# New orders of the setup work on five engines, and the mix product moved into tile 0 of a fused attention and two-layer MLP kernel

### Which function is being tuned?

```python
kv_pool = kv.reshape(B, H // r, r, W // r, r, C).mean(axis=(2, 4))   # r = 4: 12288 positions -> 768 keys
k = v = kv_pool.reshape(B, -1, C) @ w_sr                             # C = 128
s = (q @ k.transpose(0, 2, 1)) / sqrt(C);  s = s - s.max(-1, keepdims=True)
a = exp(s);  a /= a.sum(-1, keepdims=True) + 1e-09
x = a @ v                                                            # 12288 tokens x 128
h = x @ moe_w_in                                                     # d_ff = 2048
y = (maximum(h, 0) + alpha * minimum(h, 0)) @ moe_w_out
h = y @ moe2_w_in
out = (h * (1 / (1 + exp(-1.702 * h)))) @ moe2_w_out                 # 12288 x 128, float32
```

### What was edited?

The pooling on VectorE runs through its 12 chunks without maxima between them, and the maxima of tile 0's scores follow. ScalarE and GpSimd prepare the first MLP's weights in another order, alternating up and down pieces, and ScalarE splits the second MLP's weights in later chunks. The scores of tile 1 are taken two blocks later. The 16 mix products leave the attention of tile 0 and go into its chunks 3 to 9; the split of the mix goes to chunk 12. The steps of tile 1's row maximum go to chunks 4, 5 and 6, and the inverse of tile 0's sums to chunk 8. On GpSimd the second MLP's low parts come behind `subtract_max(0)`. The number of products does not change.

```diff
--- before.py
+++ after.py
@@ -63,9 +63,12 @@
     MAX_AT = (11, 12, 13)
 
     FIRST_EXP_AT = {8: 0, 9: 1, 10: 2, 12: 3, 13: 4, 15: 5}
-    FIRST_SUMS_AT = 4
-
-    W2_HI_AT = {0: 0, 1: 1, 2: 2, 3: 3, 4: 4, 5: 5, 6: 6, 7: 7}
+    FIRST_MAX_AT = (4, 5, 6)
+    FIRST_SUMS_AT = 8
+    MIX_AT = {3: (0, 1, 2), 4: (3, 4, 5), 5: (6, 7), 6: (8, 9), 7: (10, 11), 8: (12, 13), 9: (14, 15)}
+    MIX_SPLIT_AT = 12
+
+    W2_HI_AT = {3: 0, 4: 1, 5: 2, 6: 3, 7: 4, 8: 5, 10: 6, 11: 7}
     WARM_UP = 18
     CAST_ON_ACT = (1, 3, 5, 7, 9, 11, 13, 15)
 
@@ -402,13 +405,12 @@
             nc.gpsimd.memset(warm[:], 0.0).then_inc(warm_made, 1)
             nc.gpsimd.memset(lines_max[:], 0.0).then_inc(lines_cleared, 1)
             nc.gpsimd.memset(lines_inv[:], 0.0).then_inc(lines_cleared, 1)
-            keys_values_lo(0)
             pool.wait_ge(q_hi_made, 1)
             nc.gpsimd.tensor_tensor(q0_lo[:], q0_raw[:], f32(q0_hi[:]), ALU.subtract).then_inc(q_split, 1)
-            keys_values_lo(1)
-            queries_lo(1)
-            for c in range(2, KC):
+            for c in range(KC):
                 keys_values_lo(c)
+                if c == 1:
+                    queries_lo(1)
             pool.wait_ge(pooled_made, KV_CHUNKS)
             pool.wait_ge(w_in[1], DMA)
             pool.wait_ge(alpha_in, DMA)
@@ -418,16 +420,20 @@
             for i in range(PIECES):
                 pool.wait_ge(down0_scaled, i + 1)
                 scale_rows(w_raw[1], one_less, w_raw[1], i).then_inc(down0_weighed, 1)
-            for i in range(PIECES):
-                first_up_lo(i)
-            for i in range(PIECES):
-                first_down_lo(i)
+            first_up_lo(0)
+            first_up_lo(1)
+            first_down_lo(0)
+            first_up_lo(2)
+            first_down_lo(1)
+            first_up_lo(3)
+            first_down_lo(2)
+            first_down_lo(3)
+            subtract_max(0)
             for i in range(PIECES):
                 second_up_lo(i)
+            queries_lo(2)
             for i in range(PIECES):
                 second_down_lo(i)
-            subtract_max(0)
-            queries_lo(2)
             sum_exponentials(0)
             with pool.Fori(1, TILES - 2) as t:
                 subtract_max(t)
@@ -472,7 +478,7 @@
 
             def max_to_sbuf():
                 act.wait_ge(max0_spread, 1)
-                nc.scalar.copy(max_row0[:], ps_y2[:]).then_inc(max_row0_made, 1)
+                nc.scalar.copy(max_row0[:], ps_x[:]).then_inc(max_row0_made, 1)
 
             def scores_to_sbuf(b, c):
 
@@ -542,6 +548,9 @@
                         exponentials_hi(t, exp_at[f])
                     if first(t) and f in W2_HI_AT:
                         second_hi(W2_HI_AT[f])
+                    if first(t) and f == MIX_SPLIT_AT:
+                        act.wait_ge(mix_mul, 1)
+                        nc.scalar.copy(mix_hi[:], mix_ps).then_inc(mix_hi_made, 1)
                 nc.scalar.activation(warm_out[:], warm[:], ACT.Gelu_apprx_sigmoid)
 
                 for f in range(CH):
@@ -561,35 +570,35 @@
                 nc.scalar.copy(out_sb[:], ps_y2[:]).then_inc(out_made, 1)
 
             nc.scalar.activation(warm_out[:], warm[:], ACT.Exp)
+            first_queries_hi(0)
             for c in range(KC):
-                if c < 2:
-                    first_queries_hi(c)
                 keys_values_hi(c)
                 if c == 1:
+                    first_queries_hi(1)
                     begin_max()
-                if c >= 2:
-                    scores_to_sbuf(0, c - 2)
-            first_up_hi(0)
+                if c >= 3:
+                    scores_to_sbuf(0, c - 3)
+            scores_to_sbuf(0, KC - 3)
             scores_to_sbuf(0, KC - 2)
-            first_up_hi(1)
-            first_up_hi(2)
             max_to_sbuf()
             for c in range(KC + 1):
                 if c < KC:
                     first_exponentials(c)
                 if c >= 1:
                     first_exponentials_hi(c - 1)
-                if c == KC - 2:
-                    first_up_hi(3)
-            for i in range(PIECES):
-                first_down_hi(i)
+                if c in (1, 3):
+                    first_up_hi(c // 2)
+            first_down_hi(0)
+            first_up_hi(2)
             attended_hi(0)
+            first_down_hi(1)
+            first_up_hi(3)
+            relu_hi(0, 0)
+            first_down_hi(2)
+            relu_hi(0, 1)
+            first_down_hi(3)
+            relu_hi(0, 2)
             scores_to_sbuf(0, KC - 1)
-            act.wait_ge(mix_mul, 1)
-            nc.scalar.copy(mix_hi[:], mix_ps).then_inc(mix_hi_made, 1)
-            for f in range(LAG):
-                relu_hi(0, f)
-                second_hi(W2_HI_AT[f])
             tile(0, True, True)
             with act.Fori(1, TILES - 2) as t:
                 tile(t, True, True)
@@ -736,8 +745,15 @@
             def tile(t, attend, score):
                 for f in range(LAG, CH):
                     relu_lo(t, f)
+                    if first(t) and f == LAG:
+                        chunk_max(0, KC - 1)
+                    if first(t) and f in FIRST_MAX_AT:
+                        token_max(0, FIRST_MAX_AT.index(f))
                     if first(t) and f == FIRST_SUMS_AT:
                         first_inverse()
+                    if first(t) and f == MIX_SPLIT_AT:
+                        dve.wait_ge(mix_hi_made, 1)
+                        nc.vector.tensor_tensor(mix_lo[:], mix_ps, f32(mix_hi[:]), ALU.subtract).then_inc(mix_split, 1)
                     if score and f == QUERIES_AT:
                         queries_hi(t + 1)
                     if attend and f in LO_AT:
@@ -760,21 +776,19 @@
                     for f in range(LAG):
                         relu_lo(t + 1, f)
 
-            first_max_at = {7: 1, 9: 2}
             for c in range(KV_CHUNKS):
                 dve.wait_ge(kv_in[c % KV_RING], DMA * (c // KV_RING + 1))
                 nc.vector.tensor_reduce(pooled[:, c * KV_KEYS:(c + 1) * KV_KEYS], kv_raw[:, c % KV_RING], AX.X,
                                         ALU.add).then_inc(pooled_made, 1)
-                if c in first_max_at:
-                    first_chunk_max(first_max_at[c])
                 if c == 2:
                     dve.wait_ge(alpha_in, DMA)
                     nc.vector.tensor_scalar(one_less[:], alpha_sb[:], -1.0, 1.0, ALU.mult, ALU.add).then_inc(alpha_made, 1)
-            first_chunk_max(KC - 3)
+            first_chunk_max(1)
             last_keys_lo()
-            first_chunk_max(KC - 2)
-            first_chunk_max(KC - 1)
+            for c in range(2, KC):
+                first_chunk_max(c)
             first_token_max()
+            chunk_max(0, 1)
             dve.wait_ge(max_row0_made, 1)
             for c in range(KC + 3):
                 if c >= 3:
@@ -782,23 +796,15 @@
                 if c < KC:
                     nc.vector.tensor_tensor(banks0[c], banks0[c], max_row0[:], ALU.subtract).then_inc(diff0_done, 1)
             dve.wait_ge(lines_cleared, 2)
-            chunk_max(0, 1)
             chunk_max(0, 2)
             attended_lo(0)
-            chunk_max(0, 3)
-            chunk_max(0, 4)
-
             dve.wait_ge(sums0_made, 1)
             first_sums_turned()
             relu_lo(0, 0)
-            chunk_max(0, 5)
-            dve.wait_ge(mix_hi_made, 1)
-            nc.vector.tensor_tensor(mix_lo[:], mix_ps, f32(mix_hi[:]), ALU.subtract).then_inc(mix_split, 1)
-            token_max(0, 0)
+            chunk_max(0, 3)
             relu_lo(0, 1)
-            token_max(0, 1)
+            chunk_max(0, 4)
             relu_lo(0, 2)
-            token_max(0, 2)
             tile(0, True, True)
             with dve.Fori(1, TILES - 2) as t:
                 tile(t, True, True)
@@ -866,7 +872,7 @@
 
             def mix(j):
                 if j == 0:
-                    pe.wait_ge(max_row0_made, 1)
+                    pe.wait_ge(scores_out, KC - 1)
                     pe.wait_ge(w_in[2], DMA)
                 if j % (CH // PIECES) == 0:
                     pe.wait_ge(down0_scaled, j // (CH // PIECES) + 1)
@@ -912,6 +918,10 @@
             def tile(t, attend_next, score):
                 for f in range(LAG, CH):
                     up(t, 0, f)
+                    for j in MIX_AT.get(f, ()) if first(t) else ():
+                        step = mix(j)
+                        if j == CH - 1:
+                            step.then_inc(mix_mul, 1)
                     down(t, 0, f - LAG)
                     if attend_next and f in ATTEND_AT:
                         attend(t, ATTEND_AT[f])
@@ -944,41 +954,32 @@
                 keys_values(c)
                 if c >= 1:
                     first_scores(c - 1)
-                if 1 <= c < KC - 1:
-                    scores(0, c - 1)
+                if c >= 3:
+                    scores(0, c - 3)
             first_scores(KC - 1)
-            scores(0, KC - 2)
+            scores(0, KC - 3)
 
```

(23 more changed lines are left out.)

### Where does the old version spend its time?

One profiled execution on the slowest core, in us unless ns is written; L12 is line 12 of the kernel. 1 busy time (PEld: TensorE's weight loads), 2 busy tenths in 40 slices (PEclk: granted clock), 3 DMA queues, 4 the chain that ended last, 5 costly groups with the idle time before them and its releaser, 6 DMA issues.

```text
span 1304.4 us, 19643 instructions
## 1 busy us (share of the span) xinstructions
PE 1284.8 (99%) x5642; PEld 1055.2 (81%) x5642; DVE 981.8 (75%) x1736; ACT 908.5 (70%) x1574; POOL 415.8 (32%) x323
## 2 busy tenths in 40 slices
PE   7899999999999999999999999999999999999998
PEld 5678888888888888888888888888888888888886
DVE  5886877867778778687786786877868777778765
ACT  3667777677777777677777766777767767776765
POOL 4945043152240431522405315134053151340400
PEclk8999999999999999999999999999999999999999
DMA  9000001000000000000100100000001000000000
GB/s 379 18 17 25 25 8 32 8 24 24 10 31 16 16 32 8 24 24 8 32 16 16 32 8 24 24 8 32 11 21 30 11 24 24 8 24 8 17 17 9
DMA packets 17935, 36.81 MB, mean 28 GB/s; under 512 B 3456, under 2 KB 3584, under 8 KB 17280
## 3 DMA queue, kind: packets, MB, share of 16 engines
q1 hardware_dynamic: 17632, 36.54, 8.4%
q10 hardware_dynamic: 288, 0.07, 0.0%
HBM read 30.22 MB, written 6.39 MB: 28 GB/s over the span
## 4 chain that ended last, share of the span: by engine, by line
PE 97%; DVE 1%; ACT 1%; DMA 1%; SPq 0%; POOL 0%; issue 0%
PE ps_y L811 14%; PE ps_y L815 14%; PE ps_y L812 14%; PE ps_h L815 13%; PE ps_h L811 13%; PE ps_h L812 13%; PE ps_x L811 2%; PE ps_x L815 2%; PE ps_x L812 2%; PE ps_s L811 2%; PE ps_s L815 2%; PE ps_s L812 2%; DMA q_raw<-qT 1%; PE ps_y L873 0%; DVE parts_max L639 0%; DVE g_lo L710 0%
## 5 line engine op out<-in xcount | busy, mean ns | idle before, releaser
L710 DVE SCALAR_TENSOR_TENSOR g_lo<-ps_h,g_hi 128x512 fp32r<-128x512 f32 x384 | 262.4, 689 | 191.1 <-ACT g_hi L516 185.9
L377 POOL TENSOR_TENSOR s_sb<-s_sb,max_sb 128x512 f32<-128x512 f32 x138 | 179.1, 1336 | 682.9 <-DMA max_sb<-max_row 682.9
L520 ACT ACTIVATE g_full<-ps_h 128x512 f32<-128x512 f32 x384 | 229.8, 599 | 189.4 <-PE ps_h L815 178.7
L516 ACT ACTIVATE g_hi<-ps_h 128x512 fp32r<-128x512 f32 x384 | 226.2, 596 | 151.9 <-PE ps_h L815 151.3
L815 PE MATMUL ps_y<-g_lo,down_hi 128*128 128x512 f32 x768 | 299.4, 390 | 2.7 <-DVE g_lo L710 2.7
L811 PE MATMUL ps_y<-g_hi,down_hi 128*128 128x512 f32 x768 | 299.3, 390 | 0.0
L812 PE MATMUL ps_y<-g_hi,down_lo 128*128 128x512 f32 x768 | 299.0, 389 | 0.0
L720 DVE TENSOR_TENSOR g_lo<-g_full,g_hi 128x512 fp32r<-128x512 f32 x384 | 263.0, 690 | 43.7 <-ACT g_hi L524 37.0
L815 PEld LDWEIGHTS ps_y<-g_lo,down_hi 128*128 128x128 f32 x768 | 144.3, 188 | 33.7 <-DVE g_lo L710 3.6
L389 POOL TENSOR_TENSOR exp_sum<-exp_sum,s_sb 128x512 f32<-128x512 f32 x92 | 140.2, 1524 | 90.4 <-ACT s_sb L497 89.5
L812 PEld LDWEIGHTS ps_y<-g_hi,down_lo 128*128 128x128 f32 x768 | 144.4, 188 | 30.1
(11 more groups left out here) (167 smaller groups left out, 1720.4 us busy)
## 6 DMA issues: line engine op xcount, KB each, us to landing
kv_raw<-kvT SPq DMA_DIRECT2D x12, 512.0 KB, 7.1
inv_sb<-inv_row SPq DMA_DIRECT2D x24, 256.0 KB, 3.2
outT<-out_sb SPq DMA_DIRECT2D x24, 256.0 KB, 2.0
q_raw<-qT SPq DMA_DIRECT2D x23, 256.0 KB, 2.7
max_sb<-max_row SPq DMA_DIRECT2D x23, 256.0 KB, 3.1
w_raw<-w_out SPq DMA_DIRECT2D x1, 1024.0 KB, 8.5
w_raw<-w_in SPq DMA_DIRECT2D x1, 1024.0 KB, 10.5
g_full<-w_in1T SPq DMA_DIRECT2D x1, 1024.0 KB, 12.5
```

The source lines that it names most:

```text
L377: nc.gpsimd.tensor_tensor(s_sb[:, c, :], s_sb[:, c, :], max_sb[:], ALU.subtract).then_inc(diff_done, 1)
L516: nc.scalar.activation(g_hi[:, f % RING, :], ps_h[:, f % RING, :], ACT.Relu).then_inc(act_done, 1)
L520: nc.scalar.activation(g_full[:, f % RING, :], ps_h[:, f % RING, :], ACT.Gelu_apprx_sigmoid).then_inc(act_done, 1)
L710: nc.vector.scalar_tensor_tensor(g_lo[:, f % RING, :], ps_h[:, f % RING, :], 0.0, f32(g_hi[:, f % RING, :]), ALU.max, ALU.subtract).then_i ...
```

### How long did it take before?

| what | value |
|---|---|
| time, median of 3 runs | 1304.22 us (1303.91 to 1305.03) |
| the profiled execution, its time and span | 1306.2 us, 1304.4 us |
| TensorE busy, matmuls | 1284.8 us, 99% |
| VectorE busy | 981.8 us, 75% |
| ScalarE busy | 908.5 us, 70% |
| GpSimd busy | 415.8 us, 32% |
| TensorE busy in 0 to 30 us, 30 to 45.5 us | 21.93 us, 12.95 us |
| TensorE busy in 45.5 to 62 us, 62 to 76 us | 12.88 us, 14.00 us |
| granted TensorE clock in these four stretches | 0.89, 1.00, 0.90, 1.00 of full speed |

### What happened to the run time?

About level: a run takes 0.15% more time than it did.

The changed kernel took 1307.31 us (median of 20 runs, 1306.53 to 1307.95) against 1304.32 us (1303.04 to 1306.80) for the kernel before: a ratio of 1.0015, with a 95% interval of 1.0009 to 1.0021. So it is slower by 0.15%; 1299.0 us had been forecast. The runs of the kernel before fall in two groups, near 1304.2 us (12 of the 20) and near 1306.4 us. Therefore the two medians are further apart (0.23%) than the ratio says. The trace of the kernel before is of the upper group (1306.2 us) and that of the changed kernel of an execution of 1307.88 us, so that the two spans, 1304.4 and 1306.1 us, differ by 1.7 us only.

The account below looks back on a forecast made before the run. TensorE bounds the kernel from about 62 us, so only earlier work, paced by VectorE in the setup, can move the end. The first half ends near 71 us: 1304.2 - 5.3 = 1298.9 us; predicted 1299.0 us, between 1296.3 and 1302.0 us.

Parts of the forecast that it names:

- The pooling runs through: VectorE in the setup: four reductions of 1.17 us from 16.54 us, ending near 21.2 us instead of 24.51 us.
- the maxima behind it: VectorE in the setup: five maxima in a row after the pooling, the last ending near 25 us instead of 28.91 us.
- The fourth chunk near 42 us: TensorE, tile 0: its fourth chunk begins near 42 us instead of 48.56 us, 6.5 us earlier.
- bring the first attended values another 1.3 us forward: Tile 0's attention: mix and sum passes leave the space between the products, so attended values come 1.3 us sooner.
- The row maximum near 51 us: Tile 1's row maximum: ready near 51 us instead of 56.51 us, with GpSimd mostly idle beside it.
- the first exponential near 57.5 us: Tile 1's first exponential: near 57.5 us instead of 62.46 us, TensorE standing 2 to 5 us before it.
- the mix cost twice what I had put down: TensorE, inside tile 0's chunks: the mix still costs 1.8 us.
- The second half follows unchanged: Tile 0's second half: takes the same time as before, after a first half ending near 71 us.
- the strongest way to 1306 us: Row maximum stays at 56 us, TensorE's clock lower, late sum delays tile 0's second half: 1306 us; slower 0.07, within 0.2% 0.10.

### Why was the prediction wrong?

I had forecast 5.3 us less than the kernel before, and the changed kernel took 3.0 us more (1307.31 against 1304.32 us). By the two traces the forecast missed by 7.0 us: 3.0 us because the first exponential of tile 1 came late, 3.3 us because the second half of tile 0 grew longer, and 0.7 us in small terms. The lead that reached the division of tile 0 was 1.92 us, and the second half, with GpSimd's low parts of the second layer's weights beside it, took 3.32 us longer: that turned the sign.

**The pooling runs through: right; the maxima behind it: 1.3 us late.** I said that the pooling would end near 21.2 us and the last maximum over tile 0's scores near 25 us. The pooling ended at 21.51 us, where it had ended at 24.51 us, and the maximum at 26.33 us, where it had ended at 28.91 us. Between the maxima VectorE stood 0.97 us for ScalarE's high part of the last keys, which my sum didn't have. (When VectorE stood for the second block's scores, four of the 12 pooling chunks were left, which are two key blocks, not four as I wrote; the sum counts four reductions and is right.)

**The fourth chunk near 42 us: this step failed first, by 2.8 us.** It began at 44.83 us. The maxima are 1.3 us of it. The other part is the attention: I had forecast that taking the mix and the sum passes out from between its products would bring the first attended values another 1.3 us forward, but from the last maximum to their copy it took 14.73 us instead of 14.19 us. The mix did leave, but the sum passes didn't: eight of them now stand ahead of the last attention product, where four stood before. With the mix put back, at the full clock, the stretch from the first attention product to that copy took 9.32 us against 8.26 us in the kernel before, so these four passes cost about 1 us. And the clock, which I had taken to be full, fell: TensorE stood 3.21 us before the first attention product, and 11 matmuls ran at the lower of the two levels of its clock, 1.2 instead of 2.4 GHz, 0.43 us from start to start instead of 0.23 us; the granted clock of 30 to 45.5 us was 0.78, where the kernel before had 1.00. With the mix put back between the attention products it was 1.00 again. The Trainium skill, "TensorE: Matmul & The Clock Gate", section "Part 1: The HAM clock gate (the "warmup" mystery)", says that the array's clock falls when it is idle; this trace agrees. The price varied: with the same order of TensorE's work the fourth chunk came at 44.63 us where GpSimd made the second low parts early, and at 43.56 us where they were left out, both at a granted clock of 0.89. With the mix put back it came at 45.00 us, since the products take the time that the clock gives.

**The row maximum near 51 us and the first exponential near 57.5 us: late by what they inherited.** They came at 53.88 and 60.46 us. From the fourth chunk to the row maximum I had 9.0 us and it took 9.05 us; from there to the exponential 6.5 and 6.58 us. That GpSimd would be idle beside the row maximum was right too: the three small copies fell from 2.56 us to 0.55 us. Some of this was luck, for the mix cost twice what I had put down, 3.7 us instead of 1.8 us: seven chunks took 13.26 us with it and 9.52 us with the mix put back. Ahead of the row maximum only 1.1 us of that counted (9.05 against 7.92 us), and behind it TensorE stood for the exponential in either order. The new places of the maximum and the mix use up the lead of TensorE: in the two kernels that leave out the second layer's low parts the fourth chunk begins at 43.56 us with the new orders and at 48.22 us with the old ones, and the first exponential at 58.95 and 59.08 us, so that a lead of 4.66 us shrinks to 0.13 us. From the first exponential to the division it took 13.93 us, and 13.85 us before: unchanged, as forecast.

**"The second half follows unchanged": this step failed, and it turned the sign.** From the division to the last gelu of tile 0 it took 31.39 us instead of 28.07 us, a loss of 3.32 us against the 1.92 us that were still left of the lead; their difference, 1.40 us, is the difference of the two traces at the table load. The cause of these 3.3 us is the new place of the second layer's low parts on GpSimd. They run from 67.52 to 81.42 us, with the queries' low part between them, push the sum of exponentials to 90.11 us (before: 79.43 us), stretch VectorE's casts from 0.43 to 1.5 us and its two-input subtractions from 0.69 to 1.7 us, and hold up the copies of the next scores. Which of the two ways, the stretching or the held copies, costs how much was not separated. With these low parts left out the second half took 27.26 us, and the changed kernel 1303.49 us instead of 1307.31 us. With them made ahead of the row maximum the second half took 26.54 us. With this order alone put into the kernel before, its second half took 32.46 us.

**The work has no free place in either order.** Put back ahead of the row maximum in the changed kernel, it freed the second half but brought the row maximum back to 56.30 us, and the kernel took 1306.37 us. The kernel before pays too: without the work it took 1301.52 us against 1304.60 us. So the work costs 3.1 us in its old place and 3.8 us in the new one. With 2.0 us left between the kernels when it is in neither, the new place by itself explains at most 1.0 us of the 3.0 us between them. Put alone into the kernel before it took the time to 1306.57 us, because it brought the first exponential about 3 us forward and lost more than that behind the division. I had named the sum of exponentials behind the second weights as part of the strongest way to 1306 us; the delay came, but the row maximum did not stay at 56 us, and what GpSimd's instructions do to VectorE's beside them was not in it.

**What the other orders cost.** With the low parts left out of both, the changed kernel is still 2.0 us slower (1303.49 against 1301.52 us). The traces show TensorE at a granted clock of 0.88 in 62 to 76 us behind its waits for the first exponential, where the other has 1.00, and the division at 73.69 us against 72.24 us. How this splits between the mix, the placing of the maxima and the sum passes was not separated; the mix put back into the attention changed the time by 0.2 us only (1307.09 us).

**What stays open.** Of the 3.0 us between the medians the two traces show 1.7 us. The rest is that the kernel before has executions near 1304.2 us, of which there is no trace, and that the traced execution of the changed kernel was 0.6 us above its median. What sets the two groups was not found.

### What carries over to other kernels?

When an engine is given work in another place, look at both neighbours of the new place: what it delays on its own engine, and which instructions of another engine run at the same time and are stretched by it, as VectorE's casts were here from 0.43 to 1.5 us. A lead in the setup is worth nothing unless it reaches the chain that ends last, here row maximum, trip through DRAM, subtraction and exponential; an early TensorE only stands in front of it, and may come back at the lower clock. A step that is pinned to a chunk moves at the pace of the chunk: with the mix in the chunks the row maximum came 9.05 us after the fourth chunk, without it 7.92 us. And read from the diff what stands between two products after the change, not only what leaves: the mix went out here, and four more sum passes came in.

### What did the runs show of the hardware?

- Three copies of 32x16 elements on VectorE took 0.55 us with GpSimd idle, and beside GpSimd's subtractions 2.56 us (kernel before), 3.16 us (changed kernel with the second layer's low parts made ahead of the row maximum) or 1.95 us (the same with the mix put back). That an instruction is small didn't protect it.
- GpSimd's own instructions took longer too: the two groups of four low parts took 6.40 and 5.84 us in the changed kernel, and 5.50 and 5.22 us where they were made ahead of the row maximum (1.60 us each at most, 1.31 us at least).
- A wait of TensorE of 3.0 to 3.8 us in front of the first exponential was followed by a granted clock of 0.76 to 0.88 in 62 to 76 us in the three runs that had one (low parts made ahead, the mix put back into the attention, and both). Short waits were less regular: after waits of 0.79 and 0.98 us the changed kernel kept the full clock, and after 0.56 and 0.98 us the same kernel without the second low parts had 0.88. And after the same wait of 3.2 us ahead of the first attention product the stretch from 30 to 45.5 us had 0.78 in the changed kernel, and 0.89 where the second low parts were made early or left out.
